# Keys beside queries in one load, scores over 64 rows, and the first operand ahead of the last row sums

### What is the reference?

```python
# attention: q, k, v of shape (4, 8, 576, 64)
scores = scale * np.matmul(q, k.transpose(0, 1, 3, 2))
rel = pos[:, None] - pos[None, :]
mask_plain = (rel >= 0) & (rel < 32)                       # heads 0 to 3
mask_dil = (rel >= 0) & (rel < 128) & (rel % 4 == 0)       # heads 4 to 7
scores = np.where(masks, scores, -1000000000.0)
attn = np.exp(scores - max) ; attn = attn / (attn.sum(-1) + 1e-09)
x = (attn @ v) as (2304 tokens, 512)
# first feed-forward
xn = x / sqrt(mean(x * x, -1) + 1e-06) * rms_g
x = (silu(xn @ w_gate) * (xn @ w_val)) @ w_out             # 512 -> 1536 -> 512
# eight experts, weighed by a routing matrix P that is normed by rows and columns 8 times
P = exp(x @ w_gate2 - max) ; ...
out = sum over e of P[:, e] * (max(x @ w1[e], 0) @ w2[e])  # 512 -> 1024 -> 512
```

### What does the change do?

Host arrays `kT` and `qT` become one array `kqT`, whose rows hold 576 keys and then 576 queries (4608 bytes). One load per step replaces three. `q_pad`, its zeros and the semaphore for them go; a score product reads only the 64 rows of its own head. On the engines behind attention, several pieces of work change places: the high half of the first operand before the last exponentials on ScalarE, its low half before the row sums of step 14 on VectorE, `leave_out(0)` behind the sums of operands on GpSimd, and `mean_squares(1)` two products later on TensorE.

```diff
-        k_t = at("k_t", 0, [P, PAIRS, S])
-        q_pad = at("q_pad", 24576, [P, PAIRS, 2, S])
+        k_q = at("k_q", 0, [P, PAIRS, 2, S])
...
-                sp.dma_start(k_t[:, c, :],
-                             kT[bass.ds(b, 1), c, :, :].rearrange("a p n -> (a p) n")).then_inc(qk_loaded[c], 16)
-                for j in range(2):
-                    sp.dma_start(q_pad[head_rows(j), c, j, :],
-                                 qT[bass.ds(b, 1), c, head_rows(j), :].rearrange("a p n -> (a p) n")
-                                 ).then_inc(qk_loaded[c], 16)
+                sp.dma_start(k_q[:, c, :, :].rearrange("p a n -> p (a n)"),
+                             kqT[bass.ds(b, 1), c, :, :].rearrange("a p n -> (a p) n")).then_inc(qk_loaded[c], 16)
...
# GpSimd
             squares_of(STEPS - 5)
-            leave_out(0)
             pool.wait_ge(xn_ready, DC)
             sum_x2(0, (0,))
             normalise(STEPS - 2)
             sum_x2(0, (2,))
+            sum_x2(0, (3,))
             normalise(STEPS - 1)
-            sum_x2(0, (3,))
             sum_gate(1)
+            leave_out(0)
...
# TensorE
-                    if t == 1:
-                        pe.wait_ge(pads_ready, 2)
-                    elif t == 2:
+                    if t == 2:
                         pe.wait_ge(masks_ready, 2)
-                    pe.wait_ge(qk_loaded[c], 48 * b + 48)
+                    pe.wait_ge(qk_loaded[c], 16 * b + 16)
...
-                                                q_pad[:, c, j, i * QT:(i + 1) * QT],
-                                                k_t[:, c, key_start(i):key_start(i) + KW],
+                                                k_q[head_rows(j), c, 1, i * QT:(i + 1) * QT],
+                                                k_q[head_rows(j), c, 0, key_start(i):key_start(i) + KW],
...
-                    elif isinstance(q, int) and q == 2 and n == P5:
+                    elif isinstance(q, int) and q == 2 and n == C11:
                         mean_squares(1)
...
# ScalarE
             copy_turned(STEPS - 3, 1)
+            split_x2(0, X_FIRST[:1])
             exps(STEPS - 1, 0, TILES)
...
-                    split_x2(0, X_FIRST[:3])
+                    split_x2(0, X_FIRST[1:3])
...
-                    split_x2(0, X_FIRST[4:5])
+                    split_x2(0, X_FIRST[4:6])
                     copy_u2(0, GATE_BANK)
+                    split_x2(0, X_FIRST[6:])
                     for part in range(THIRDS):
                         copy_turned(STEPS - 1, part)
-                    split_x2(0, X_FIRST[5:])
...
-                    for part in range(3):
+                    for part in range(3 if k else 2):
                         upper_gate(k + 1, part)
...
                 copy_p5(2 * k + 1)
+                if k == 0:
+                    upper_gate(1, 2)
                 copy_u2(2 * k + 1, VAL_BANK)
...
# VectorE
-            for j in range(2):
-                nc.vector.memset(q_pad[head_rows(1 - j), 0, j, :], 0.0).then_inc(consts_ready, 1)
...
             normalise(1, (0, 1))
-            sum_rows(STEPS - 2)
             normalise(1, (2, 3))
...
-            leave_x2(0, X_FIRST[:2])
+            leave_x2(0, X_FIRST[:1])
+            sum_rows(STEPS - 2)
+            leave_x2(0, X_FIRST[1:2])
...
             sum_rows(STEPS - 1)
             leave_x2(0, X_FIRST[3:5])
             write_x(STEPS - 2)
-            leave_x2(0, X_FIRST[5:6])
+            leave_x2(0, X_FIRST[5:])
             add_squares_of(STEPS - 5)
-            leave_x2(0, X_FIRST[6:])
```

More of the change, by code:

```diff
@@ L89, in key_start, with build @@
     return 0 if tile == 0 else tile * QT - WINDOW
-def build(nc, qT, kT, v_win, w_gate1, w_val1, w_out1, rms_g, w_gate2, w1, w2, out):
+def build(nc, kqT, v_win, w_gate1, w_val1, w_out1, rms_g, w_gate2, w1, w2, out):
     with ExitStack() as ctx:
@@ L165, in build @@
         consts_ready = sem("consts_ready")
-        pads_ready = sem("pads_ready")
         small_loaded = sem("small_loaded")
@@ L764, in _ @@
                 nc.tensor.matmul(ps[:, 3, 0:P], ones[:], ones[:], start=True, stop=True)
-            pe.wait_ge(consts_ready, 4)
+            pe.wait_ge(consts_ready, 2)
             pe.wait_ge(masks_ready, 1)
@@ L1114, in _ @@
             nc.scalar.activation(small[:, 3:4], ones[:, 0:1], ACT.Exp)
-            act.wait_ge(consts_ready, 4)
+            act.wait_ge(consts_ready, 2)
             for t in range(STEPS):
@@ L1306, in _ @@
             nc.vector.memset(ones[:], 1.0).then_inc(ones_ready, 1)
-            for j in range(2):
-                nc.vector.memset(q_pad[head_rows(1 - j), 0, j, :], 0.0).then_inc(consts_ready, 1)
             for constant, value in ((eps_rms, 1e-6), (mean_w, 1.0 / D)):
                 nc.vector.memset(constant[:], value).then_inc(consts_ready, 1)
-            for j in range(2):
-                nc.vector.memset(q_pad[head_rows(1 - j), 1:, j, :], 0.0).then_inc(pads_ready, 1)
             def maxima(t):
@@ L1720 @@
     arrays = {
-        "qT": turned(q), "kT": turned(k), "v_win": v_win,
+        "kqT": np.concatenate([turned(k), turned(q)], axis=3), "v_win": v_win,
         "w_gate1": moe_w_gate, "w_val1": moe_w_val, "w_out1": moe_w_out, "rms_g": moe_rms_g,
```

### What does the profiler show before the change?

The page is one execution under the profiler, slowest core; times in us unless marked ns, Lnnn a source line. Parts: engine busy times, 40 slices in busy tenths (PEclk is TensorE's granted clock), DMA queues, the critical chain, the costliest instruction groups (busy, mean ns, idle before and its releaser), DMA issues.

```text
span 2045.7 us, 31205 instructions
## 1 busy us (share of the span) xinstructions
PE 2019.8 (99%) x11382; PEld 1850.3 (90%) x11382; DVE 1354.3 (66%) x2082; ACT 798.5 (39%) x1558; POOL 620.4 (30%) x598
## 2 busy tenths in 40 slices
PE   8899999999999999999999999999999999999999
PEld 6689999999989899899899999989988998998998
DVE  6978778777667655555555554555558677777776
ACT  5754545455432233233223323322334343343332
POOL 5755454444311211211211212112124333333331
PEclk9999999999999999999999999999999999999999
DMA  9601212112010110110110100101103211211221
GB/s 233 156 22 62 83 63 69 65 62 81 24 42 21 42 42 21 41 41 21 41 41 21 41 33 28 41 21 41 42 21 127 79 62 62 82 62 62 74 70 62
DMA packets 85576, 117.66 MB, mean 58 GB/s; under 512 B 5120, under 2 KB 56832, under 8 KB 85504
## 3 DMA queue, kind: packets, MB, share of 16 engines
q1 hardware_dynamic: 85504, 116.69, 18.0%
HBM read 111.95 MB, written 4.72 MB: 57 GB/s over the span
## 4 chain that ended last, share of the span: by engine, by line
PE 94%; DVE 3%; issue 1%; POOL 1%; ACT 1%; DMA 0%; SPq 0%; DVEq 0%; ACTq 0%; POOLq 0%
PE ps L810 15%; PE ps L800 15%; PE ps L801 15%; PE ps L812 15%; PE ps L799 15%; PE ps L811 15%; PE ps L699 1%; PE ps L716 1%; PE ps L731 0%; POOL expo L499 0%; DVE act_lo L1463 0%; DVE row_max L1320 0%; PE ps L695 0%; DVE denom L1330 0%; DVE acc L1602 0%
## 5 line engine op out<-in xcount | busy, mean ns | idle before, releaser
L810 PE MATMUL ps<-x,w_hi 128*128 128x384 f32 x1848 | 623.8, 338 | 7.1 <-DVE y_c L1436 3.4
L812 PE MATMUL ps<-x,w_lo 128*128 128x384 f32 x1848 | 620.7, 336 | 0.0
L811 PE MATMUL ps<-x,w_hi 128*128 128x384 f32 x1848 | 619.8, 335 | 0.0
L1579 DVE SCALAR_TENSOR_TENSOR acc<-ps,prob,acc 128x512 f32<-128x512 f32 x528 | 382.7, 747 | 165.9 <-PE ps L801 165.9
L799 PE MATMUL ps<-w_hi,h_hi 128*128 128x512 f32 x1152 | 449.6, 390 | 1.1 <-DVE acc L1579 1.1
L801 PE MATMUL ps<-w_hi,h_lo 128*128 128x512 f32 x1152 | 450.6, 391 | 0.0
L800 PE MATMUL ps<-w_lo,h_hi 128*128 128x512 f32 x1152 | 450.3, 391 | 0.0
L810 PEld LDWEIGHTS ps<-x,w_hi 128*128 128x128 f32 x1848 | 347.9, 188 | 18.9 <-issue 3.4
L1436 DVE TENSOR_TENSOR y_c<-ps,y_c 128x384 f32<-128x384 f32 x132 | 73.5, 557 | 433.6 <-PE ps L812 433.6
L1074 ACT ACTIVATE ps<-ps 128x384 f32<-128x384 f32 x132 | 62.7, 475 | 753.2 <-PE ps L812 753.0
L811 PEld LDWEIGHTS ps<-x,w_hi 128*128 128x128 f32 x1848 | 348.0, 188 | 2.5
(11 more groups left out here) (147 smaller groups left out, 2309.3 us busy)
## 6 DMA issues: line engine op xcount, KB each, us to landing
w_raw<-w SPq DMA_DIRECT2D x128, 512.0 KB, 4.2
w_raw<-w_gate SPq DMA_DIRECT2D x18, 512.0 KB, 4.9
val_raw<-w_val SPq DMA_DIRECT2D x18, 512.0 KB, 3.6
w_raw<-w_out SPq DMA_DIRECT2D x18, 512.0 KB, 3.8
v_t<-v_win SPq DMA_DIRECT2D x16, 432.0 KB, 6.9
k_t<-kT SPq DMA_DIRECT2D x16, 288.0 KB, 7.0
q_pad<-qT SPq DMA_DIRECT2D x32, 144.0 KB, 7.6
result<-acc SPq DMA_DIRECT2D x5, 768.0 KB, 3.9
```

Of the source, the lines that this page charges most:

```text
L810: nc.tensor.matmul(dst, hi, x_hi, start=(opens and c == 0), stop=False, skip_group_check=True)
L811: nc.tensor.matmul(dst, hi, x_lo, start=False, stop=False, skip_group_check=True)
L812: last = nc.tensor.matmul(dst, lo, x_hi, start=False, stop=(c == HALF_D - 1), skip_group_check=True)
L1579: nc.vector.scalar_tensor_tensor(out=o, in0=y, scalar=weight, in1=o, op0=ALU.mult, op1=ALU.add).then_inc(o_free, 1)
```

### What were the times without the change?

| what | before |
|---|---|
| time, median of 3 | 2046.8 us |
| the profiled execution's own time | 2047.51 us |
| its span | 2045.7 us |
| TensorE busy | 2019.8 us (99%) |
| VectorE busy | 1354.3 us (66%) |
| ScalarE busy | 798.5 us (39%) |
| GpSimd busy | 620.4 us (30%) |
| TensorE's part of the chain that ended last | 94% |
| `k_t` loads | 16 of 288.0 KB, 7.0 us from issue to landing |
| `q_pad` loads | 32 of 144.0 KB, 7.6 us |
| `v_t` loads | 16 of 432.0 KB, 6.9 us |

### Did it help?

About level: a run takes 0.37% less time than it did.

The changed kernel takes 2041.17 us (median of 6 executions, 2040.08 to 2042.36) where the kernel before, on the same chips, takes 2048.9 us (2046.22 to 2051.73). The ratio is 0.9963, 95% interval 0.9953 to 0.9973: faster by 0.27% to 0.47%, about 7.6 us. The profiled execution took 2040.81 us, its span is 2039.0 us (2045.7 before).

The account below looks back on a forecast made before the run. TensorE bounds the kernel from about 150 us, so only earlier feed-forward products count. 1.5 us in attention, 3.5 at the seam and nothing for the mean squares make 5 us off: 2041.8 us, range 2036.5 to 2046.5.

Parts of the forecast that it names:

- The load term: In attention, from 28 to 36 us and later: shorter score products, fewer issues, longer packets; 1.5 us gain, 0 to 5 possible.
- The reading of the 2.4 us wait in attention as late data: In attention TensorE has slack only where data are late: waits before weighing v total 4.8 us, the longest 2.4 us.
- Scores over 64 instead of 128 rows: In attention: shorter score products help from 28 to 36 us only as far as longer packets move faster; no separate time.
- the seam: Behind attention, TensorE waits 3.1 us for low halves and 2.7 us for y_c; new orders gain 3.5 us together.
- the first operand's place: At the seam: first low half ready some 2.5 us earlier; first product gains, the second keeps about 1 us.
- the sixth operand, the last low half and y_c: At the seam: these come 3 to 4 us earlier, and most of the 2.7 us wait for y_c goes.
- The mean squares: Moved two products back on TensorE: removes a wait under 1 us, delays the root; counted as nothing.
- The way in which it could have ended slower: 3 us lost clock and 2 us waits against the gain: 2047 us, 2050 with half the seam gain; slower 0.08.
- a late root: After the moved mean squares: the later root holds up the gate's activations, part of the slower case.
- never idle: From about 150 us on TensorE is never idle and untouched, so only bringing feed-forward products forward counts, microsecond for microsecond.

### Why was the prediction right, and where a term was mis-sized?

The prediction was 2041.8 us within 2036.5 to 2046.5 us; the change takes 2041.17 us. That the number is met within 0.6 us is partly luck. The prediction took 5 us off the 2046.8 us of three executions; over six the kernel before takes 2048.9 us, and the gain is 7.6 us. Had the kernel before come to 2046.8 us again, the ratio of 0.9963 would give 2039.2 us. The way and the range were right, the gain was forecast a third too small.

**The main cause.** The gain of 7.6 us has two halves, each shown alone on the chip. Only the one load per step and the scores over 64 rows: 0.9978 of the time before, about 4.5 us. Only the orders behind attention: 0.9978 as well. Within the first half it is the load: the changed kernel with three loads of 2304-byte rows put back, scores still over 64 rows, took 2042.74 us, ratio 0.9979, and so gave about 3.3 us back (the kernel before, timed beside it, took 2047.84 us there). Cut at fixed marks, the mean of the profiled executions gives the same account. The maxima of the last attention step start at 90.4 us in four profiles with short rows and at 86.8 us in six with long ones, 3.6 us earlier. From there to the opening of the second chain's columns it takes 29.1 us in three with the old orders and 25.8 in five with all the orders of that stretch changed, 3.3 us less. From there to the spread of the third token block it takes 22.9 us in the same three and 22.0 in six with the mean squares at their new place, about 1 us less. That is 7.9 us against 7.6 measured.

**The load term, said to be 1.5 us with 0 to 5 possible: too small.** The prediction held that longer packets help only as far as they move faster, "which no row shows", and counted little. They do move faster: up to 60 us the DMA engines moved 249 GB/s with the queue busy 94.4% in the changed kernel, 235 GB/s at 98.3% before, and 232 GB/s with the short rows put back. The load was worth 3.3 to 4.5 us. But the gain doesn't grow evenly with the bytes. 1.3 us are there at the start: the first maxima lie at 7.8 us on average with long rows and at 9.1 us with short ones, because with short rows TensorE waits 0.6 to 1.2 us for loads of queries, and in two of four profiles then works through the first step at half pace. From the first to the fifth maxima both kinds take the same 15.7 us, although the DMA engines are busy throughout. At the sixth maxima the lead is 3.8 us, and 3.6 at the last. In between lie TensorE's holes and the granted clock behind them: up to 88 us TensorE lost 3.4 to 5.1 us of clock in the four profiles with short rows (3.8 on average) and 0 to 1.7 us in the six with long ones (1.1). So the 2.3 us beyond the start go along with clock that isn't lost. How the load brings that about was not tried.

**The reading of the 2.4 us wait in attention as late data: wrong in its mechanism.** The prediction took TensorE's idle time in front of the weighing of v for a wait for v. In the chain of waits of the kernel before it lies inside a group:

```profile
27.85 0.67 PE ps L731 x17
28.51 2.38 issue
30.89 0.69 PE ps L731 x7
```

The program waits only at the first product of each third, and 17 is not a multiple of the 12 records of a third, so no data was waited for. In the changed kernel the same hole stands at 42.75 us, 2.35 us long, again behind 17 records. No load of data explains that; one packet of the queue for instructions lies in the microsecond from 28 in the one trace and from 42 in the other, which suggests that TensorE waited for its instructions while the DMA engines were full. All ten profiles have such a hole, 1.5 to 2.4 us long and with 7 of the 24 records still to come, and in each a packet of that queue lies in the microsecond in which the hole starts or in one of the two before it. With long rows it always starts at 42.4 to 42.8 us; with short ones at 27.4 to 28.5 us in three and at 45.6 us in the fourth. The cause stays open.

**Scores over 64 instead of 128 rows.** The prediction gave them no time of their own, rightly: 20 records took 0.98 us before and 0.97 us in the changed kernel. The Trainium skill, "TensorE: Matmul & The Clock Gate", section "Step-by-step: what each phase is for", says of the weight load that the number of rows doesn't matter to it; the trace agrees, for load and product together.

**The stretch behind attention, the seam, said to be 3.5 us: right in size, its parts not.** It got 3.3 us shorter, and the waits of TensorE for low halves and y_c went from 5.8 to 2.3 us. The waits alone don't make that gain: those for ScalarE's copies rose from 2.1 to 4.1 us, and over the stretch TensorE was idle 5.1 to 5.4 us in five profiles with the new orders against 7.3 to 8.2 in three with the old ones. The rest is granted clock, of which it lost 1.8 us in each of the five and 3.5 to 4.0 in the three, a term that its sum didn't have. The prediction gave about 1 us to the first operand's place. Its low half did start earlier, 5.06 us behind the last maxima instead of 7.81, but with this place alone undone the kernel took 2039.35 us, ratio 0.9955, and the stretch was 0.8 us shorter still: the place brings the first product forward by 0.8 us, and the waits for ScalarE's copies grow by 0.9 to 1.7 us. The rest was put down to the sixth operand, the last low half and y_c. With these places undone, the wait for y_c came back at 2.2 us in the profiled execution, but the kernel took 2039.83 us, ratio 0.9962, no slower than the change. So the orders as a whole are shown to carry this half; which of them does is open, and that either of the two groups is enough by itself was not ruled out.

**The mean squares, counted as nothing.** Moved back alone, the granted clock is 0.50 behind them for a whole stretch of 4 us and it takes 25.3 us to the spread instead of 21.5 and 23.0; the time was 2042.48 us at 0.9972 against 0.9963, within the intervals. So their place is worth about 1 us by the means of the profiles, and that isn't shown by the times. The prediction priced it by the wait in front of them, 0.9 us. What moves the stretch is whether the clock falls at them: with the new place it takes 21.3 to 21.5 us in four profiles without a fall and 23.0 us in two with one, with the old place the clock fell in all four. That the new place makes the fall rarer is not shown by so few.

**The way in which it could have ended slower** was lost clock in attention and a late root, put at 2047 us, or 2050 with half the gain behind attention. (The terms give about 2048.5 for the second; 2050 holds only if the gain in attention is dropped too.) It didn't come: the granted clock lost up to 260 us was 8.6 and 10.2 us in two profiles of the kernel before, 3.4 and 5.1 us in two of the changed one. These losses lie partly under waits for other engines, so they don't add to the stretches above; they are the same time seen from TensorE. TensorE isn't quite "never idle" from 150 us on, as the prediction had it: it waits 2.9 us there before and 3.0 us in the changed kernel, so nothing hangs on it.

### What carries over to other kernels?

Where the page shows the DMA engines over 95% busy through a stage, don't price a change of the loads by the waits that name a DMA; those came to 0.6 us here, and the load was worth 3.3 to 4.5 us. Compare instead when each step begins in several executions of both kernels: here that showed 1.3 us at the start and the rest around one hole with a lower clock behind it. When five engines work through fixed orders, bringing one operand forward turns its wait into another's: cut the trace at two marks that no order moves and compare the stretch, over more than one execution. Count the granted clock as a term beside the waits. And check where inside a group a hole lies before calling it a wait for data.

### What did the runs show that was not expected?

- Loads of 128 rows of 4608 bytes moved 249 to 263 GB/s up to 60 us in six profiles, three loads of 2304-byte rows for the same bytes 230 to 240 GB/s in four.
- The time of one kernel varies by more than the terms argued about: the kernel before took 2042.14 to 2052.63 us in 23 executions, and its two profiles differ by 3.2 us between the first and the last maxima.
- In six of ten profiles the granted clock fell during 24 products of one column each or right behind them. In the second profile of the changed kernel it was 0.57 from 130 to 134 us although TensorE had been busy in all 8 us before.
